# Pairs of heads in a scan on TensorE: the distance between two pairs changed from three levels to two

## The edit

SLOTS goes from 3 * 8 + 6 = 30 to 2 * 8 + 6 = 22. A pair starts every second slot, so three pairs are under way, at levels l, l + 2 and l + 4. The PSUM banks of the levels belong to levels and no longer to pairs: levels 0 and 1 use banks 2 and 3, levels 2 and 3 bank 4, levels 4 and 5 bank 5. TensorE's list of a slot (pe_jobs) puts transposes and state jobs between the levels of different pairs. VectorE takes a level right behind the scaling of the same level. r2 has five buffers for four. GpSimd scales r2 before it joins products of w, and its subtractions for the low halves of weights have a list of slots of their own. Weight loads, the transposes of w_sg and the early dense groups move to other slots.

```diff
-    SLOTS = 3 * NP + LEVELS
+    SLOTS = 2 * NP + LEVELS
...
-        return [(q, slot - 3 * q) for q in (slot // 3 - 1, slot // 3) if 0 <= q < NP and 0 <= slot - 3 * q < LEVELS]
-
-    def pair_jobs(slot):
-
-        a = slot // 3
-        if slot % 3 == 0:
-            jobs = [("kt", a - 2), ("w", a + 1), ("u", a - 2)]
-        elif slot % 3 == 1:
-            jobs = [("k", a + 1), ("y", a - 2)]
+        return [(q, slot - 2 * q) for q in (slot // 2 - 2, slot // 2 - 1, slot // 2)
+                if 0 <= q < NP and 0 <= slot - 2 * q < LEVELS]
+
+    def pe_jobs(slot):
+
+        a = slot // 2
+        if slot % 2 == 0:
+            jobs = [("kt", a - 3), ("level", a - 2, 4), ("level", a - 1, 2), ("w", a + 1), ("level", a, 0), ("u", a - 3),
+                    ("k", a + 1)]
         else:
-            jobs = [("r", a + 1)]
-        return [(kind, q) for kind, q in jobs if 0 <= q < NP]
+            jobs = [("level", a - 2, 5), ("level", a - 1, 3), ("r", a + 1), ("level", a, 1), ("y", a - 3)]
+        jobs = [job for job in jobs if 0 <= job[1] < NP]
+        jobs += [("sg", SG_SLOTS.index(slot))] if slot in SG_SLOTS else []
+        return jobs + EARLY_DENSE.get(slot, [])
 
     def side_jobs(slot):
-
-
-        jobs = [("sg", SG_SLOTS.index(slot))] if slot in SG_SLOTS else []
-        return pair_jobs(slot) + jobs + EARLY_DENSE.get(slot, [])
-
-    SG_SLOTS = [3, 4, 6, 7, 9, 10]
-    EARLY_DENSE = {21: [("V", 0, 0), ("V", 0, 1)], 22: [("V", 0, 2), ("V", 0, 3)], 23: [("V", 0, 4), ("V", 0, 5)],
-                   24: [("U", 0, 0), ("U", 0, 1)], 25: [("U", 0, 2), ("U", 0, 3)], 26: [("U", 0, 4), ("U", 0, 5)],
-                   27: [("U", 0, 6)], 28: [("U", 0, 7)]}
+        return [job for job in pe_jobs(slot) if job[0] != "level"]
+
+    SG_SLOTS = [3, 5, 7, 9, 11, 13]
+    EARLY_DENSE = {16: [("V", 0, 0), ("V", 0, 1)], 17: [("V", 0, 2), ("V", 0, 3)], 18: [("V", 0, 4), ("V", 0, 5)],
+                   19: [("U", 0, 0), ("U", 0, 1), ("U", 0, 2)], 20: [("U", 0, 3), ("U", 0, 4), ("U", 0, 5)],
+                   21: [("U", 0, 6), ("U", 0, 7)]}
...
-        a, found = slot // 3, []
-        for q, l in ([(a, 4), (a, 5), (a + 1, 0)], [(a + 1, 1), (a + 1, 2)], [(a + 1, 3)])[slot % 3]:
-            if 0 < q < NP:
-                found.append((q, l))
-        return found
+        return [(q, slot - 2 * q + 1) for q in range(1, NP) if 0 <= slot - 2 * q + 1 < LEVELS]
...
-    SPLITS = {6: ("in", 0), 7: ("in", 1), 8: ("in", 2), 9: ("in", 3), 10: ("in", 4), 11: ("in", 5),
-              12: ("sg", 0), 13: ("sg", 1), 14: ("sg", 2), 15: ("sg", 3), 16: ("sg", 4), 17: ("sg", 5),
-              18: ("out", 0), 19: ("out", 1), 20: ("out", 2)}
+    SPLITS = {2: ("in", 0), 3: ("in", 1), 4: ("in", 2), 5: ("in", 3), 6: ("in", 4), 7: ("in", 5),
+              8: ("sg", 0), 9: ("sg", 1), 10: ("sg", 2), 11: ("sg", 3), 12: ("sg", 4), 13: ("sg", 5),
+              14: ("out", 0), 15: ("out", 1), 16: ("out", 2)}
+    LOW_SLOTS = [3, 4, 5, 6, 7, 8, 14, 15, 16, 17, 18, 19, 20, 20, 21]
...
-        kT, r2, aT, vt = [None] * 4, [None] * 4, [None] * 4, [None] * 4
+        kT, r2, aT, vt = [None] * 4, [None] * 5, [None] * 4, [None] * 4
+        r2[4] = under("r24", [P, 2, S], F32)
...
-        level = [ps[:, 2:4, :], ps[:, 4:6, :]]
+        young, middle, old = ps[:, 2:4, :], ps[:, 4, :], ps[:, 5, :]
         ybanks = ps[:, 6:8, :]
+        first_k_banks = ps[:, 4:6, :]
...
+        def level_bank(l):
+
+            return (young[:, 0, :], young[:, 0, :], middle, middle, old, old)[l]
+
         def turn_banks(job):
             kind, q = job
             if job == ("r", 0) or kind == "kt":
                 return ybanks
-            return level[1] if job == ("k", 0) else turn
+            return first_k_banks if job == ("k", 0) else turn
...
             load_pair(2)
+            sp.dma_start(win_raw[:, :, :], w_in.rearrange("(m p) f -> p m f", p=P)).then_inc(win_in, 16)
+            load_pair(3)
+            load_sg(0)
+            load_sg(1)
             load_v(0)
-            for t in range(C):
+            load_pair(4)
+            for t in range(2, C):
                 load_sg(t)
             load_v(1)
-            load_pair(3)
-            sp.dma_start(win_raw[:, :, :], w_in.rearrange("(m p) f -> p m f", p=P)).then_inc(win_in, 16)
+            load_pair(5)
             load_v(2)
             load_v(3)
             sp.dma_start(wout_raw[:, :, :], w_out.rearrange("(m p) f -> p m f", p=P)).then_inc(wout_in, 16)
-            sp.dma_start(bbc[:, :], b_sg.rearrange("(a s) -> a s", a=1).broadcast_to([P, S])).then_inc(bias_in, 16)
             for q in range(NP):
-                if q + 4 < NP:
-                    load_pair(q + 4)
                 store_y(q)
                 if q + 4 < NP:
                     load_v(q + 4)
+                if q + 6 < NP:
+                    load_pair(q + 6)
+            sp.wait_ge(turned, turn_at[("r", 6)] + 1)
+            sp.dma_start(bbc[:, :], b_sg.rearrange("(a s) -> a s", a=1).broadcast_to([P, S])).then_inc(bias_in, 16)
...
-            for s in (2, 3):
+            for s in (2, 3, 4):
                 nc.gpsimd.memset(r2[s][:, :, :], 0.0).then_inc(late_zeroed, 1)
 
             for slot in range(SLOTS):
-                for q, l in joins(slot):
-                    join(q, l)
                 for q, l in level_jobs(slot):
                     if l >= DVE_R:
                         scale_r(q, l)
-                low_half(slot)
+                for q, l in joins(slot):
+                    join(q, l)
+                for n in range(PIECES):
+                    if LOW_SLOTS[n] == slot:
+                        low_half(n)
...
-                if slot == 18:
+                if slot == 15:
                     for m in range(MT):
                         high_x(0, m)
-                if slot == 24:
+                if slot == 18:
                     root(0)
-                if slot == 25:
+                if slot == 19:
...
-                        level[q % 2][:, :, 0:HF].rearrange("p b (m t) -> p b m t", t=CH))
+                        young[:, :, 0:HF].rearrange("p b (m t) -> p b m t", t=CH))
...
-                for kind, q in pair_jobs(slot - 1) if slot else []:
-                    if kind == "k":
-                        first_k(q)
-                    elif kind == "r":
-                        first_r(q)
+                for job in side_jobs(slot - 1) if slot else []:
+                    if job[0] == "k":
+                        first_k(job[1])
+                    elif job[0] == "r":
+                        first_r(job[1])
                 for q, l in level_jobs(slot):
                     if l:
                         scale_k(q, l)
                     if 0 < l < DVE_R:
                         scale_r(q, l)
-                for q, l in level_jobs(slot):
                     take_level(q, l)
                 if slot == 0:
                     for s in (2, 3):
                         nc.vector.memset(aT[s][:, :, :, :], 0.0).then_inc(zeroed, 1)
-                for kind, q in pair_jobs(slot):
-                    if kind == "u":
-                        chain(q)
-                if slot == 18:
+                for job in side_jobs(slot):
+                    if job[0] == "u":
+                        chain(job[1])
+                if slot == 15:
                     for m in range(MT):
                         low_x(0, m)
-                if slot == 19:
+                if slot == 16:
                     dve.wait_ge(params_in, 48)
                     nc.vector.tensor_scalar(omk[:, :], muk[:, :], -1.0, 1.0, ALU.mult, ALU.add).then_inc(om_made, 1)
                     nc.vector.tensor_scalar(omr[:, :], mur[:, :], -1.0, 1.0, ALU.mult, ALU.add).then_inc(om_made, 1)
-                if slot == 24:
+                if slot == 18:
                     norm(0)
-                if slot == 25:
+                if slot == 19:
...
-                    if q == 1:
-                        pe.wait_ge(k_scaled, k_at(0, 0))
-                    if q >= 2:
-                        pe.wait_ge(masked, level_at(q - 2, LEVELS - 1) + 1)
+                    if q:
+                        pe.wait_ge(masked, level_at(q - 1, 1) + 1)
                 else:
                     pe.wait_ge(k_scaled, k_at(q, l - 1))
                     if l <= DVE_R:
                         pe.wait_ge(r_scaled_dve, r_at(q, l - 1))
                     else:
                         pe.wait_ge(r_scaled_pool, pool_r_at(q, l - 1))
-                    pe.wait_ge(masked, level_at(q, max(l - 2, 0)) + 1)
+                    if l % 2:
+                        pe.wait_ge(masked, level_at(q, l - 1) + 1)
+                    elif q:
+                        pe.wait_ge(masked, level_at(q - 1, l + 1) + 1)
                 for c in range(C):
                     for g in range(2):
                         s = slice(c * P + g * CH, c * P + (g + 1) * CH)
                         if l == 0:
                             ins = nc.tensor.matmul(
```

(38 more changed lines are left out.)

## What the kernel has to compute

```python
for t in range(S):                       # _attn_ref; B, H, S, D = 2, 8, 768, 48
    cur = einsum('bhd,bhe->bhde', u[None] * kt, vt)
    y[:, :, t] = einsum('bhd,bhde->bhe', rt, state + cur)
    state = wt[:, :, :, None] * state + einsum('bhd,bhe->bhde', kt, vt)
...
h = gelu_tanh(x @ w_in); u, v = halves(h)        # _moe_ref
v_s = einsum('ts,bsd->btd', w_sg, layer_norm(v) * g_ln) + b_sg
x = x + (u * v_s) @ w_out
...
k = max(xk @ w_k, 0); r = sigmoid(xr @ w_r)      # _moe2_ref
out = r * (k * k @ w_v)
```

## The kernel as it stood

| | |
|---|---|
| median of 3 runs | 449.48 us (448.78 to 451.25) |
| the profiled execution | 453.91 us, its span 452.2 us |
| TensorE matmul (PE) | 390.1 us busy, 86% of the span |
| VectorE (DVE) | 259.6 us, 57% |
| ScalarE (ACT) | 182.5 us, 40% |
| GpSimd (POOL) | 145.1 us, 32% |

### Its profile

One profiled execution on the slowest core, in us unless ns is written; L12 is line 12 of the kernel. 1 busy time (PEld: TensorE's weight loads), 2 busy tenths in 40 slices (PEclk: granted clock), 3 DMA queues, 4 the chain that ended last, 5 costly groups with the idle time before them and its releaser, 6 DMA issues.

```text
span 452.2 us, 9083 instructions
## 1 busy us (share of the span) xinstructions
PE 390.1 (86%) x3836; PEld 367.9 (81%) x3836; DVE 259.6 (57%) x369; ACT 182.5 (40%) x318; POOL 145.1 (32%) x153
## 2 busy tenths in 40 slices
PE   3767687867676679988699999999999999999997
PEld 2656577757666568877599989999999999999997
DVE  6735575768596972667326543599879601565001
ACT  4332554454455233245332140662686630265100
POOL 7624253748393931331000000052195000084000
PEclk9955896988798857999599999999999999999999
DMA  8996423241420100101010000030500001100011
GB/s 157 255 268 194 80 57 77 48 87 39 95 55 2 28 1 1 28 2 28 1 28 1 1 0 1 0 141 0 191 4 1 0 19 52 36 0 1 0 54 52
DMA packets 58584, 23.59 MB, mean 52 GB/s; under 512 B 52656, under 2 KB 56112, under 8 KB 58544
## 3 DMA queue, kind: packets, MB, share of 16 engines
q1 hardware_dynamic: 58544, 23.02, 20.2%
HBM read 18.29 MB, written 2.36 MB: 46 GB/s over the span
## 4 chain that ended last, share of the span: by engine, by line
PE 79%; issue 8%; DVE 7%; ACT 4%; DMA 1%; SPq 1%; ACTq 0%; DVEq 0%
PE ps L1164 18%; PE ps L1165 18%; PE ps L1166 18%; PE ps L1155 7%; PE ps L1151 5%; DVE kT L849 4%; PE ps L1121 3%; PE ps L1088 3%; PE ps L1110 3%; PE ps L1093 2%; PE ps L1098 1%; ACT ktok L641 1%; PE ps L1126 1%; ACT r L619 1%; DVE vn_l L942 1%
## 5 line engine op out<-in xcount | busy, mean ns | idle before, releaser
L1155 PE MATMUL ps<-r,kT 112*64 112x64 f32 x960 | 40.8, 249 | 29.4 <-issue 21.7
L1155 PEld LDWEIGHTS ps<-r,kT 112*64 112x64 f32 x960 | 37.0, 161 | 35.2 <-issue 25.9
L849 DVE TENSOR_TENSOR kT<-kT,wb 112x384 f32<-112x384 f32 x40 | 41.0, 1032 | 30.5 <-PE ps L1155 29.2
L601 POOL TENSOR_TENSOR sq_f<-sq_f 128x384 f32<-128x384 f32 x32 | 33.7, 1071 | 74.9 <-ACT sq_f L734 74.8
L546 POOL TENSOR_TENSOR r<-r,wb 112x768 f32<-112x768 f32 x24 | 39.9, 1663 | 50.8 <-PE ps L1155 50.8
L1010 DVE TENSOR_TENSOR ot<-ps,ee 128x384 f32<-128x384 f32 x12 | 6.7, 558 | 54.6 <-PE ps L1166 54.6
L995 DVE TENSOR_TENSOR sq_l<-sq_f,sq_h 128x384 fp32r<-128x384 f32 x32 | 27.7, 864 | 10.3 <-ACT sq_h L739 10.3
L1166 PE MATMUL ps<-xk_h,wk_l 128*128 128x384 f32 x96 | 32.2, 335 | 0.0
L1165 PE MATMUL ps<-xk_l,wk_h 128*128 128x384 f32 x96 | 32.2, 335 | 0.0
L1164 PE MATMUL ps<-xk_h,wk_h 128*128 128x384 f32 x96 | 32.2, 335 | 0.0
L1164 PE MATMUL ps<-wv_h,sq_h 128*128 128x384 f32 x96 | 32.1, 334 | 0.0
(11 more groups left out here) (150 smaller groups left out, 994.6 us busy)
## 6 DMA issues: line engine op xcount, KB each, us to landing
tok_w<-in_w_dram SPq DMA_DIRECT2D x16, 144.0 KB, 3.0
tok_k<-in_k_dram SPq DMA_DIRECT2D x16, 144.0 KB, 3.3
tok_r<-in_r_dram SPq DMA_DIRECT2D x16, 144.0 KB, 3.1
vt<-in_v_dram SPq DMA_DIRECT2D x16, 144.0 KB, 3.3
sgn<-in_moe_w_sg_dram SPq DMA_DIRECT2D x6, 384.0 KB, 5.1
out_dram<-ot SPq DMA_DIRECT2D x12, 192.0 KB, 1.9
xT<-yT SPq DMA_DIRECT2D x12, 144.0 KB, 2.7
win_raw<-in_moe_w_in_dram SPq DMA_DIRECT2D x1, 1536.0 KB, 9.1
```

Of the source, the lines that this page charges most:

```text
L601: nc.gpsimd.tensor_tensor(t, t, t, ALU.mult).then_inc(k_sq, 1)
L849: nc.vector.tensor_tensor(t, t, pair_of(h, 1, q).unsqueeze(2).broadcast_to([ROWS, S // (2 * h), h]), ALU.mult).then_inc(k_scaled, 1)
L1155: ins = nc.tensor.matmul(level[q % 2][CHUNK[g], l % 2, c * CH:(c + 1) * CH].rearrange("p (x t) -> p x t", x=2), kT[q % 4][0:ROWS, s], righ ...
```

## A guess before measuring

Until about 240 us the eight pairs' slots set the end, with TensorE idle time to take: seven intervals 30 us shorter, drain 9 us longer, about 20 saved on 449.5. Predicted 431 us, 8 times in 10 between 421 and 443.

## Measured

New time over old: 0.9629, so faster.

The kernel after takes 432.9 us (median of 4 runs, 429.45 to 434.47) against 449.13 us: a ratio of 0.9629, with an interval of 0.9548 to 0.9709. Ratios are taken over executions in the faster of the two states in which a kernel can run, and medians over all, so a ratio is not quite that of the two medians. The profiled execution took 431.57 us, its span is 429.8 us: 22.4 us less than the 452.2 us before. The medians are only 16.2 us apart, for the profiled execution of the kernel before took 453.91 us, 4.8 us more than its median, and that of the kernel after 1.3 us less than its own; a comparison of the two traces shows some 6 us that the change did not bring.

A forecast was written before the change was run, and what follows sets the result against it.

The forecast's parts named there:

- a third pair and the transposes take the idle time: Between levels on TensorE: a third pair and transposes set there take idle time, about 42 us over seven pair intervals.
- the wait is VectorE's 3.41 us: Between levels: TensorE's gap of about 6 us a pair is waiting while VectorE scales kT for 3.41 us.
- only idle time can go, TensorE's 16 to 17.7 us a pair is the floor: Pair intervals: no matmul, copy or scaling is removed, so only TensorE's idle time can go; its 16 to 17.7 us remains.
- Terms of the sum: Whole kernel: seven intervals take 123 us for 153, 30 less; the drain adds 9; about 20 us saved on 449.5.
- The first two intervals of the eight pairs: Start of the eight pairs: 31 us for both intervals, which the loads still fill (0.90 of the DMA share).
- The five others: Steady intervals behind the first two: 18.5 us each, where a steady pair took 22.39 us before.
- The drain: Behind the last pair's start: some 9 us longer on 75, as more of one pair's levels, kt, u and y fall there.
- The rival of the prediction: Scalings on VectorE and GpSimd slow each other, intervals stay at 22 us, kernel about 456 us; chance of slower 0.08.

## Afterwards

### Why the time was right and the cause only in part

The time came out as forecast, 432.9 us against 431. The reason given was that a third pair and the transposes, set between the levels, fill the time in which TensorE waits for VectorE. The transposes between the levels do bring the gain; the third pair is not needed for it; and the wait for GpSimd, which the change also removes, was not in the account.

**The main cause.** In the kernel before GpSimd had, in its queue, a scaling that TensorE's next level needs (r2 of the older pair) behind a product of w (a join) that needs the next pair's w. TensorE transposed that w after both levels of the slot, so GpSimd waited 7.83 us, scaled from 122.79 to 124.34 us, and TensorE, idle for 1.80 us, began its next levels at 124.45 us. The same wait stands ahead of TensorE's levels in six pairs of that trace, with 0.9 to 1.0 us in three and 1.8 us in three, and each time the level begins 0.10 to 0.11 us after GpSimd's scaling ends. The change removes it in two ways at once. It moves GpSimd's scaling ahead of the joins: that edit alone, put into the kernel before, gave 434.7 us (ratio 0.969, interval 0.962 to 0.975). And it puts the transposes between the levels on TensorE, so that w comes earlier (GpSimd waits 3.8 to 4.4 us for it) and other work covers the waits: that alone gave 433.4 us (0.970, 0.960 to 0.980). Both with all the smaller edits, but two pairs under way as before, gave 428.1 us (0.957, 0.949 to 0.964). VectorE's new order alone gave nothing (1.0007). The banks by level, the fifth buffer of r2 and the loads were not run by themselves; with GpSimd's and VectorE's order they gave 435.7 us, no more than GpSimd's order alone. Nor is all of GpSimd's share traced: with its order alone the five intervals behind the first two are 2.2 us shorter each than in the kernel before (21.1 against 23.3 us), of which the wait itself is 1.0 or 1.8 us.

In the table "all" are GpSimd's and VectorE's order, banks, buffers and loads; "slots" are the new places of w_sg, the splitting of weights and the early dense groups.

| pairs under way | transposes spread on TensorE | other edits | us | ratio |
|---|---|---|---|---|
| two | no | none | 449.4 | 1 |
| two | no | GpSimd's order | 434.7 | 0.969 |
| two | no | all, old slots | 435.7 | 0.976 |
| two | yes | none | 433.4 | 0.970 |
| two | yes | all, old slots | 428.1 | 0.957 |
| three | no | all, new slots | 445.7 | 0.996 |
| three (the change) | yes | all, new slots | 432.9 | 0.963 |
| three | yes | all, new slots, w_sg elsewhere | 423.6 | 0.947 |

**Step "a third pair and the transposes take the idle time": right for the transposes, not shown for the third pair.** Without the spreading, three pairs with their new slots were 10 us slower than two pairs with the old ones (445.7 us, ratio 0.996, interval 0.992 to 1.000; and 435.7 us, ratio 0.976, interval 0.964 to 0.988). With it the intervals of 0.957 and 0.963 overlap, so the third pair as it came brought no gain that these runs show. Part of the reason is known: in the new slots the transposes of w_sg stood last in odd slots, where their banks are still read by VectorE's first scaling of r. TensorE waited ahead of the six groups of them 1.99 to 6.4 us each, 19.9 us in all, and 24.2 us without the spreading; with two pairs and the old slots it was 3.2 and 3.9 us. So the comparisons of two pairs with three hold this wait too, and the third pair's own part is not separated in them. With five of the six behind level 0 instead, three pairs took 423.6 us (ratio 0.947, interval 0.940 to 0.954) and two steady pairs 16.08 and 15.67 us, with TensorE busy for 14.2 us of each. That is 4.5 us under the best kernel with two pairs, but these intervals overlap as well, and so what the third pair is worth when well fed stays open.

**Step "the wait is VectorE's 3.41 us": half the picture.** That wait, for VectorE's scaling of kT, was real, but the chain of waits before had a second one per pair, marked only "issue":
```profile
121.16 1.48 PE ps L1110 x42
122.64 1.80 issue
124.45 0.93 PE ps L1155 x24
```
The row of 1.80 us, which names no engine, was passed over, and its removal paid. The timeline of all engines around it shows its owner: the GpSimd line that ends 0.1 us before TensorE starts.

**Step "only idle time can go, TensorE's 16 to 17.7 us a pair is the floor": failed.** Over the same 2,576 matmuls 14.0 of the 22.4 us between the two traces are matmuls that became shorter and 8.4 us are idle time. The trace before is of an execution 4.8 us above its median; against a trace of that kernel with VectorE's order changed alone, 449.64 us long, it is 9.2 and 8.7 us. So about half of the gain is shorter matmuls, which the forecast had put at nothing. The floor itself was made by the waits: behind a gap of 4.4 us with 0.77 us of matmuls the granted clock was 0.50, that is the 1.2 GHz level, for 3.8 us, and the 24 matmuls of level 0 took 2.81 us; in a steady pair of the kernel after they take 1.53 us, with a granted clock of 1.00 (2.4 GHz) around 115.73 us. That the gap does this was shown by filling it: with 4.0 to 5.2 us of matmuls that nobody reads in five of the gaps the 24 matmuls of level 0 took 1.48 us behind each, with a granted clock of 1.00 in all five places, and the kernel before became faster by 0.9% (0.991, 0.987 to 0.995). The Trainium skill, page "TensorE: Matmul & The Clock Gate", Part 1, says that "the default state is throttled, and activity releases the throttle"; the trace agrees, with 0.50 behind the wait and 1.00 with the filler in it.

**Terms of the sum.** The first two intervals of the eight pairs were put at 31 us, 5 us less than before, and took 30.81 us; but with VectorE's order changed alone, which moves nothing, they took 31.92 us, so most of the 5 us was the trace before and not the change. The five others were put at 18.5 us each and took 17.65 us ((131.27 - 43.02) / 5). The drain, the stretch behind the start of the last pair, was put 9 us longer and grew by 11.2 us (65.95 to 77.17 us up to the first w_sg group): TensorE's work in it by 5.6 us and its idle time by 5.6 us. The largest wait in the drain:
```profile
192.46 2.58 PE L1116 MATMUL ps<-vt,ktok 128*64 128x48 f32 x44 [6.94 <-ACT ktok L648]
```
ScalarE's copy of kT for the last pair stood in its queue behind the normalization of batch 0, which the change moved up against it; before, the largest wait in the drain was 4.44 us. Against the trace before, the terms give 22.4 us saved and not the forecast's 20 us, and the medians give 16.2 us. So shorter intervals than forecast, a longer drain, and a trace before that was slower than the kernel's median partly cancelled: that the sum came within 2 us is in part luck, and no proof of its terms.

**The rival of the prediction**, that VectorE and GpSimd slow each other until each interval stays at 22 us and nothing is won, did not come true in the change: a steady pair took 17.84 us with VectorE busy for 13.26 us. Its 456 us does not follow from its own figures either: with the first two intervals as they were, five at 22 us and 9 us more in the drain they give about 452 us. The slowing itself is there. In the kernel after, scalings of kT with GpSimd multiplying and with GpSimd still:
```profile
136.35 3.02 POOL L553 TENSOR_TENSOR r<-r,wb 112x768 f32<-112x768 f32 x2
137.41 2.38 DVE L856 TENSOR_TENSOR kT<-kT,wb 112x384 f32<-112x384 f32 x1
...
142.75 0.55 DVE L856 TENSOR_TENSOR kT<-kT,wb 112x384 f32<-112x384 f32 x1
...
143.74 1.80 POOL L553 TENSOR_TENSOR r<-r,wb 112x768 f32<-112x768 f32 x1 [1.79 <-PE ps L1162]
```
The same multiplication takes 0.55 us alone and 2.38 us when it begins under GpSimd's: it ends at 139.79 us, 0.42 us after the second of GpSimd's two. The Trainium skill, page "SBUF — State Buffer", section "SBUF: two separate sides", says that a VectorE instruction with two inputs in SBUF and a GpSimd instruction that reads SBUF take a shared pair of ports as an exclusive lock, held for a whole instruction. The trace agrees in that VectorE's multiplication ends only after GpSimd's; here it waited past both of them.

### What to carry to other kernels

Before adding more work in flight, look at every queue that runs in program order for a cheap instruction that waits for something late and stands ahead of one that the critical engine needs; exchanging two loops on GpSimd brought about 14 us of 449 here. Follow each wait of the busiest engine to the instruction that ends just before it, also where the profile names no releaser. And do not take an engine's busy time as its floor when the granted clock beside it is under 1: here about half of the gain was in shorter matmuls.

### What was not expected of the hardware

Adding 4.0 to 5.2 us of unused matmuls in each of five gaps made a kernel faster, by 4 to 5 us in 449, because the matmuls behind ran faster: level 0 took 1.48 us and not 2.81 us, at a granted clock of 1.00 and not 0.50. Shorter gaps were followed by either level of the clock: in the kernel after the same six transposes of w_sg, behind the same wait of 1.99 us, took 1.51 us once and 0.84 us another time. With three pairs and the levels first, behind a gap of 2.59 us, two levels took 2.76 us and not 1.55 us.
